# Gate preparation in six chunks of 128 columns, key products ahead of the spread of rows, more filler matmuls in two rounds

## The edit

Gates come in six parts of 128 columns. Parts 0 and 1 are worked out before the rounds; part c+1 is worked out in the odd round 2c-1 by VectorE (`gates`, after that round's `weights`), its high parts are copied by ScalarE in round 2c, and its low parts follow on VectorE in round 2c ahead of that round's `weights`. Before, one part of 512 columns was scanned ahead of round 0's `weights`, finished after it, and its low parts came after round 1's. Some memsets go from VectorE to GpSimd, or ahead of the gates' arrival, and one copy to ScalarE. On GpSimd the key products of a round come ahead of `spread_rows` for two rounds later. `warm`, which issues n unused matmuls (two instructions each in the trace), goes from 4 to 6 in round 0 and from 4 to 12 in round 1. The small gate tiles shrink, and some share space with later tiles.

```diff
-        part = [slice(0, P), slice(P, 2 * P), slice(2 * P, S)]
+        part = [slice(P * p, P * p + P) for p in range(NC)]
...
         @block.gpsimd
+            pool.memset(u_s[64:96], 0.0).then_inc(u_zero, 1)
+            pool.memset(g_r[0:32].bitcast(F32), 0.0).then_inc(u_zero, 1)
...
-                if b == 0 and c < 3:
+                if b == 0:
                     pool.wait_ge(g_done, c + 1)
...
-                if hf + 2 < NHF:
-                    spread_rows(hf + 2)
                 if c < NC - 1:
                     ...
                         pool.tensor_tensor(kw_s[:, b, a], k_nat(c, b, a), ...).then_inc(kw_ready, 1)
+                if hf + 2 < NHF:
+                    spread_rows(hf + 2)
...
         @block.scalar
+            act.activation(const_s[64:P, 2 * P:2 * P + 10], const_s[0:64, 2 * P:2 * P + 10], ACT.Copy)\
+                .then_inc(const_two, 1)
...
                     if hf == 0:
                         gates_high(1)
-                        parities(2)
-                    if hf == 1:
-                        gates_high(2)
+                        parities(2, NC)
...
+                if b == 0 and 2 <= c + 1 < NC:
+                    gates_high(c + 1)
...
         @block.vector
+            dve.memset(st_b[32:64, :], 0.0)
+            dve.memset(out_b[32:64, :], 0.0).then_inc(out_cleared, 1)
             dve.wait_ge(gates_in, 16)
+            def gates(p):
+                if p:
+                    link(dve.tensor_copy(m_s[:, 0:1], m_s[:, P:P + 1]))
+                link(dve.tensor_tensor_scan(m_s[:, 1:P + 1], f_in[:, part[p]], i_in[:, part[p]],
+                                            m_s[:, 0:1] if p else GBIG, ALU.add, ALU.max))
+                dve.tensor_tensor(i_in[:, part[p]], i_in[:, part[p]], m_s[:, 1:P + 1], ALU.subtract)\
+                    .then_inc(i_ready, 1)
+                link(dve.tensor_tensor(g_s[:], f_in[:, part[p]], m_s[:, 0:P], ALU.add))
+                link(dve.tensor_tensor(g_s[:], g_s[:], m_s[:, 1:P + 1], ALU.subtract))
+                ...
+                dve.tensor_tensor_scan(g_cum[:], cut[:], g_s[:], 0.0, ALU.mult, ALU.add).then_inc(gcum_ready, 1)
+                ...
+                dve.tensor_tensor(u_s[64:80], i_in[:, part[p]], g_cum[:], ALU.subtract).then_inc(u_ready, 1)
...
-            maxima(1)
-            forget_gates(1)
-            gate_sums(1)
-            key_gates(1)
-            dve.memset(st_b[32:64, :], 0.0)
-            dve.memset(out_b[32:64, :], 0.0).then_inc(out_cleared, 1)
-            maxima(2)
+            gates(1)
...
+                if i % 2 == 0 and 2 <= i // 2 + 1 < NC:
+                    gates_low(i // 2 + 1)
                 if i < NHF:
                     weights(i, 0)
                     weights(i, 1)
...
                 if i == 0:
                     gates_low(1)
-                    keys_low(1)
-                    forget_gates(2)
-                    gate_sums(2)
-                    key_gates(2)
-                if i == 1:
-                    gates_low(2)
-                    keys_low(2)
+                if i % 2 == 1 and 2 <= (i + 3) // 2 < NC:
+                    gates((i + 3) // 2)
...
         @block.tensor
                 if i < 2:
-                    warm(4)
+                    warm(6 + 6 * i)
```

More of the change, by code:

```diff
@@ L85, in mixture_kernel @@
         den = sb(att, "den", [P, 2, 8])
[L87 to L94, removed]
+        g_cum = sb(att, "g_cum", [16, P])
+        cut = sb(att, "cut", [16, P])
+        m_s = sb(att, "m_s", [16, P + 1])
         e_t = sb(att, "e_t", [P, 4, P])
@@ L101, in mixture_kernel @@
         l_max = sb(att, "l_max", [P, NL])
+        with ExitStack() as gt:
+            kept_x = sb(gt, "kept_x", [P, 7, DM])
+            fi = sb(gt, "fi", [16, 2, S])
         x_s = sb(att, "x_s", [P, NT, DM])
@@ L134, in mixture_kernel @@
         u_ready = sem("u_ready")
+        u_zero = sem("u_zero")
         ident_in = sem("ident_in")
@@ L236, in mixture_kernel @@
         d_q = num_t[:, 0:3, :]
+        u_s = l_q[:, NL - 1, :]
+        g_s = st_tmp[0:16].rearrange("p h d -> p (h d)")[:, 0:P]
         token = lambda hf: (hf % 2) * NC + hf // 2
@@ L264, in nat_here @@
             eng.wait_ge(nat_in[c % 2], 16 * (c // 2 + 1))
-        part = [slice(0, P), slice(P, 2 * P), slice(2 * P, S)]
-        part_of = lambda c: min(c, 2)
+        part = [slice(P * p, P * p + P) for p in range(NC)]
         def place(n):
@@ L399, in _ @@
                 pool.memset(qk_s[32:64, slot, 0], 0.0).then_inc(pool_zero, 1)
+            pool.memset(u_s[64:96], 0.0).then_inc(u_zero, 1)
+            pool.memset(g_r[0:32].bitcast(F32), 0.0).then_inc(u_zero, 1)
             pool.wait_ge(pool_zero, 2)
+            pool.wait_ge(u_zero, 2)
             pool.wait_ge(const_two, 1)
@@ L466, in _, with parities @@
             act.wait_ge(const_in, 16)
-            def parities(p):
-                n = part[p].stop - part[p].start
-                act.activation(gu[0:64, :, part[p]], mark[0:64].unsqueeze(2).to_broadcast([64, 2, n]),
+            act.activation(const_s[64:P, 2 * P:2 * P + 10], const_s[0:64, 2 * P:2 * P + 10], ACT.Copy)\
+                .then_inc(const_two, 1)
+            def parities(p0, p1):
+                n = P * (p1 - p0)
+                act.activation(gu[0:64, :, P * p0:P * p1], mark[0:64].unsqueeze(2).to_broadcast([64, 2, n]),
                                ACT.Copy).then_inc(gu_marks, 1)
@@ L473, in gates_high @@
                 act.wait_ge(gcum_ready, p + 1)
-                act.activation(g_r[0:16, part[p]], g_cum[:, part[p]], ACT.Copy).then_inc(gr_hi, 1)
+                if p == 0:
+                    act.wait_ge(u_zero, 2)
+                act.activation(g_r[0:16, part[p]], g_cum[:], ACT.Copy).then_inc(gr_hi, 1)
                 act.wait_ge(u_ready, p + 1)
                 for a in range(2):
-                    act.activation(gu[64:96, a, part[p]], u_s[64:96, part[p]], ACT.Copy,
+                    act.activation(gu[64:96, a, part[p]], u_s[64:96], ACT.Copy,
                                    scale=mark[64:96, a:a + 1]).then_inc(gu_hi, 1)
-            parities(0)
+            parities(0, 1)
             act.activation(g_x[32:64].rearrange("p b r t -> p (b r) t"),
@@ L484, in _ @@
             gates_high(0)
-            parities(1)
+            parities(1, 2)
             act.activation(marks[0:64], const_s[0:64, 2 * P + 10:CONST], ACT.Copy).then_inc(marks_ready, 1)
@@ L518, in _ @@
                         gates_high(1)
-                        parities(2)
-                    if hf == 1:
-                        gates_high(2)
+                        parities(2, NC)
                     if c >= 1:
-                        if hf == 2:
-                            act.wait_ge(gu_done, 6)
                         act.wait_ge(spread_ready, hf - 1)
@@ L648, in _ @@
             link(dve.memset(cut[:], 1.0))
[L649 to L652, removed]
+            dve.memset(cut[:, 0:1], 0.0)
+            link(dve.memset(m_s[:, 0:1], 0.0))
+            dve.memset(st_b[32:64, :], 0.0)
+            dve.memset(out_b[32:64, :], 0.0).then_inc(out_cleared, 1)
             dve.wait_ge(gates_in, 16)
             f_in, i_in = fi[:, 0, :], fi[:, 1, :]
-            cuts = cut[:].rearrange("p c t -> p (c t)")
@@ L657, in maxima @@
[L657 to L666, removed]
-                    .then_inc(i_ready, 1)
-                link(dve.tensor_tensor(g_s[:, now], f_in[:, now], m_s[:, last], ALU.add))
-                link(dve.tensor_tensor(g_s[:, now], g_s[:, now], m_s[:, now], ALU.subtract))
@@ L671, in gate_sums @@
[L671 to L676, removed]
+            def gates(p):
[4 more added lines that the diff above has]
+                dve.tensor_tensor(i_in[:, part[p]], i_in[:, part[p]], m_s[:, 1:P + 1], ALU.subtract)\
+                    .then_inc(i_ready, 1)
+                link(dve.tensor_tensor(g_s[:], f_in[:, part[p]], m_s[:, 0:P], ALU.add))
+                link(dve.tensor_tensor(g_s[:], g_s[:], m_s[:, 1:P + 1], ALU.subtract))
+                if p == 0:
+                    link(dve.memset(g_s[:, 0:1], 0.0))
+                dve.tensor_tensor_scan(g_cum[:], cut[:], g_s[:], 0.0, ALU.mult, ALU.add).then_inc(gcum_ready, 1)
@@ L677, in key_gates @@
                 dve.wait_ge(gcum_ready, p + 1)
                 dve.wait_ge(i_ready, p + 1)
-                dve.tensor_tensor(u_s[64:80, part[p]], i_s[:, part[p]], g_cum[:, part[p]], ALU.subtract)\
-                    .then_inc(u_ready, 1)
+                if p == 0:
+                    dve.wait_ge(u_zero, 2)
+                dve.tensor_tensor(u_s[64:80], i_in[:, part[p]], g_cum[:], ALU.subtract).then_inc(u_ready, 1)
             def gates_low(p):
                 dve.wait_ge(gr_hi, p + 1)
-                dve.tensor_tensor(g_r[32:48, part[p]], g_cum[:, part[p]], g_r[0:16, part[p]], ALU.subtract)\
+                dve.tensor_tensor(g_r[32:48, part[p]], g_cum[:], g_r[0:16, part[p]], ALU.subtract)\
@@ L685, in gates_low @@
```

(17 more changed lines are left out.)

## The program it belongs to

```python
def _attn_ref(q, k, v, i_gate, f_gate, o_gate):
    ...
    for t in range(S):                                    # S = 768
        m_new = np.maximum(f_gate[:, :, t] + m, i_gate[:, :, t])
        f_stab = np.exp(f_gate[:, :, t] + m - m_new)
        i_stab = np.exp(i_gate[:, :, t] - m_new)
        m = m_new
        C = f_stab * C + i_stab * outer(v_t, k_t)
        n = f_stab * n + i_stab * k_t
        y_t = sigmoid(o_t) * (C @ q_t) / max(|n . q_t|, 1)
# then: x = y as (1536, 320); x = soft mixture of 8 experts (x); out = mixture of 4 experts (x)
```

## Where the time went without the edit

| | |
|---|---|
| median of 3 runs | 347.09 us (342.44 to 347.86) |
| profiled execution, its own time | 345.95 us |
| its span in the profile | 344.5 us |
| busy share of the span | PE 93%, DVE 52%, ACT 40%, POOL 28% |
| granted TensorE clock by slices of 8.6 us, first five | 0.9, 0.9, 0.5, 0.5, 0.7 |
| same, slices from 43 us to the end | 0.9 to 1.0 (one, at 103 us, 0.8 or so) |
| DVE busy from 62 to 70 us | 6.21 of 8.00 us |
| last attention round's matmuls end | about 91 us |

### Profiler output for the unedited kernel

The page is one execution under the profiler, slowest core; times in us unless marked ns, Lnnn a source line. Parts: engine busy times, 40 slices in busy tenths (PEclk is TensorE's granted clock), DMA queues, the critical chain, the costliest instruction groups (busy, mean ns, idle before and its releaser), DMA issues.

```text
span 344.5 us, 6657 instructions
## 1 busy us (share of the span) xinstructions
PE 319.9 (93%) x2660; PEld 275.3 (80%) x2660; DVE 178.0 (52%) x344; ACT 138.4 (40%) x288; POOL 95.0 (28%) x108
## 2 busy tenths in 40 slices
PE   4559998999898999799999999999999999999995
PEld 4437866876663436699999999999999999999995
DVE  7995587676633204645353536353535353544533
ACT  5453535464222306535434334534334444332231
POOL 5376466651000004004414204414204424100000
PEclk9955799999998999999999999999999999999999
DMA  6999989998563999992000000000000000002112
GB/s 156 314 301 250 301 273 258 294 263 262 178 181 96 339 326 347 316 320 91 2 0 0 2 0 4 0 2 0 2 0 0 2 0 2 0 3 76 44 34 77
DMA packets 20886, 44.06 MB, mean 128 GB/s; under 512 B 1736, under 2 KB 15752, under 8 KB 20376
## 3 DMA queue, kind: packets, MB, share of 16 engines
q1 hardware_dynamic: 19880, 37.05, 36.2%
q10 hardware_dynamic: 976, 6.59, 6.3%
HBM read 41.67 MB, written 1.97 MB: 127 GB/s over the span
## 4 chain that ended last, share of the span: by engine, by line
PE 69%; DVE 4%; issue 1%; ACT 1%; DVEq 0%; ACTq 0%
PE psum L1171 17%; PE psum L1172 16%; PE psum L1173 16%; PE psum L1156 6%; PE psum L1087 4%; PE psum L1109 3%; PE psum L915 1%; PE psum L1142 1%; PE psum L1144 1%; DVE w_lo L882 1%; PE psum L1101 1%; DVE c_t L833 1%; PE psum L1147 0%; PE psum L1063 0%; DVE x_s L744 0%
## 5 line engine op out<-in xcount | busy, mean ns | idle before, releaser
L1171 PE MATMUL psum<-w_hi,h_hi 128*128 128x320 f32 x384 | 120.0, 312 | 1.2 <-DVE h_lo L892 1.2
L892 DVE SCALAR_TENSOR_TENSOR h_lo<-psum,h_hi 128x512 fp32r<-128x512 f32 x96 | 66.3, 691 | 104.0 <-ACT h_hi L618 104.0
L1172 PE MATMUL psum<-w_lo,h_hi 128*128 128x320 f32 x384 | 118.9, 310 | 0.0
L1173 PE MATMUL psum<-w_hi,h_lo 128*128 128x320 f32 x384 | 118.6, 309 | 0.0
L618 ACT ACTIVATE h_hi<-psum 128x512 fp32r<-128x512 f32 x96 | 57.3, 597 | 115.7 <-PE psum L1156 115.7
L1171 PEld LDWEIGHTS psum<-w_hi,h_hi 128*128 128x128 f32 x384 | 72.1, 188 | 4.1 <-DVE h_lo L892 3.9
L1172 PEld LDWEIGHTS psum<-w_lo,h_hi 128*128 128x128 f32 x384 | 72.1, 188 | 3.5
L1173 PEld LDWEIGHTS psum<-w_hi,h_lo 128*128 128x128 f32 x384 | 72.4, 188 | 0.0
L1156 PE MATMUL psum<-c_t,g_mix 128*128 128x512 f32 x96 | 37.7, 394 | 0.5 <-DVE g_mix L861 0.5
L454 POOL TENSOR_TENSOR w_lo<-ring,w_hi 128x320 fp32r<-128x320 f32 x24 | 21.0, 876 | 50.5 <-ACT w_hi L597 50.5
L448 POOL TENSOR_TENSOR w_lo<-ring,w_hi 128x512 fp32r<-128x512 f32 x12 | 15.3, 1296 | 62.0 <-ACT w_hi L573 62.0
(11 more groups left out here) (151 smaller groups left out, 373.4 us busy)
## 6 DMA issues: line engine op xcount, KB each, us to landing
ring<-in_w2a SPq DMA_DIRECT2D x14, 640.0 KB, 17.3
ring<-in_w1a SPq DMA_DIRECT2D x7, 1024.0 KB, 20.6
ring<-in_w2b SPq DMA_DIRECT2D x8, 640.0 KB, 11.7
ring<-in_w1b SPq DMA_DIRECT2D x4, 1024.0 KB, 11.4
nat_s<-in_nat ACTq DMA_DIRECT2D x4, 968.0 KB, 10.1
qk_s<-in_qk_t ACTq DMA_DIRECT2D x8, 320.0 KB
nat_s<-in_nat SPq DMA_DIRECT2D x2, 968.0 KB, 11.2
out<-acc SPq DMA_DIRECT2D x12, 160.0 KB, 2.0
```

The costliest lines, as they stand in the source:

```text
L892: dve.scalar_tensor_tensor(out=h_lo[:, i % HB], in0=bank[i % 2][:], scalar=0.0, in1=h_hi[:, i % HB], op0=ALU.max, op1=ALU.subtract)\
L1171: pe.matmul(o, hi, w2_hi[:, f, :], start=(f == 0), stop=False)
L1172: pe.matmul(o, hi, w2_lo[:, f, :], start=False, stop=False)
L1173: ins = pe.matmul(o, lo, w2_hi[:, f, :], start=False, stop=(f == FT - 1))
```

## On the chip

The kernel now needs 2.6% more time.

The changed kernel takes 354.52 us (353.52 to 355.19) where the kernel before takes 347.04 us: ratio 1.026, 95% interval 1.016 to 1.036. That is slower, by 7.5 us (the interval leaves open whether by more than 2%); 344.5 was forecast, and the time lies above the range. The profiled execution spans 353.0 us against 344.5. Some executions of a kernel take over 1.5% longer than its fastest; the ratios leave these out, the medians do not.

What follows compares the result with a forecast made beforehand. No engine was taken as full for long: the rounds are a loop between TensorE and VectorE. 347.1 less 9.6 (start 4.6, clock 5.0) plus 7.0 for gates gave 344.5 us, 8 times in 10 between 338.5 and 350.

Steps and rivals of the forecast that it cites:

- a loss of 1.8 us for each pair: Rounds, gate work on VectorE: each pair of rounds loses 1.8 us, 7 us in all over four pairs.
- The price of the work: Inside the rounds: a gate chunk 3.5 us and its low parts 1.39 us, up to 4.9 us per pair, four times.
- VectorE's idle share of the middle rounds: Middle rounds: VectorE idle for 1.79 of 8 us, taken as about 2.6 us of a pair of 11.8 us.
- The start: Up to round 1's weights: they start near 18.4 us instead of 23.03, paced by the filler, 4.6 us earlier.
- The cause named: Before round 1's weights: 512 gate columns in VectorE's way and key products behind the spread of rows; 4.6 us.
- The clock at the start: Slow rounds from round 1's to 3's weights: filler bridges idle time, the clock stays up, about 5.0 us come back.
- The strongest way to slower: Middle rounds: VectorE becomes the bound, each pair loses 3.8 us, 15 us in all, 352.5 us; slower by over 2%: 0.08.
- the strongest rival: Rounds, GpSimd: key products ahead of the spread of rows make the rounds longer; raised in the experiments, no chance given.
- what follows the last round only shifts: Behind the last round: the part after it only shifts with the rounds; no gain or loss of its own forecast.

## Afterwards

### Why the prediction was wrong

The main cause of the outcome is the gate work that VectorE now does inside the rounds. With that work left out (and ScalarE's copies that hang on it), the time from round 1's weights to round 9's fell from 66.2 to 50.8 us, and the changed kernel took 340.2 us instead of 354.5: the work costs some 14 us, more than the 7.5 by which the kernel became slower.

1. **The step that failed: "a loss of 1.8 us for each pair" of rounds** (from one odd round's weights to the next odd round's). Measured between the weights of rounds 3 and 9 a pair lost 5.2 us (17.0 us on average instead of 11.8). The price of the work was right: 4.9 us forecast for a chunk of gates and its low parts, 5.0 us found (36.28 to 39.50 and 43.72 to 45.52 us). Wrong was how much of it would hide. The forecast took VectorE's idle share of the middle rounds, 1.79 of 8 us, as idle time of a whole pair that the work could fill. But all of the work stands between an odd round's weights and the next even round's, and there the trace of before shows only one longer wait of VectorE, ahead of the query product. It was 0.50, 1.38 and 1.28 us in the three stretches; the rest is a chain of its own instructions (trace of the kernel before; in brackets the wait and what ended it):

```profile
42.52 1.58 DVE L770 TENSOR_TENSOR q_e<-qk_s,e_t 104x512 f32<-104x512 f32 x1 [0.50 <-ACT e_t L528]
...
54.19 0.69 DVE L770 TENSOR_TENSOR q_e<-qk_s,e_t 104x512 f32<-104x512 f32 x1 [1.38 <-issue]
...
66.78 0.69 DVE L770 TENSOR_TENSOR q_e<-qk_s,e_t 104x512 f32<-104x512 f32 x1 [1.28 <-issue]
```

So 5.0 less 1.1 us on average, about 4 us, had to come out, and these stretches grew by 3.6 us each (in the first the query product itself became shorter, 0.69 instead of 1.58 us). Which of VectorE's waits the new work meets had to be read, not the sum of its idle time.

2. **What the forecast left out: the loss sets off a second one on TensorE.** While VectorE worked on gates, TensorE waited, between the weights of rounds 3 and 4 in pieces of 2.0, 0.5 and 1.5 us, and what followed ran at about half rate: the granted clock from even to odd weights was 0.64 to 0.66 against 1.00 before, and these stretches grew by 1.6 us each. With unused matmuls put into these waits the clock stayed at 1.00 in two of three such stretches, they fell by 1.7 and 1.3 us, and the kernel took 351.4 us; in the third a wait of 1.81 us was left, and the clock fell to 0.74. The Trainium skill, page "TensorE: Matmul & The Clock Gate", section "HAM oscillation", describes a loop that starts every pass at half rate after a wait for its data; the trace agrees, with a clock of about 0.65 in each second round, though the wait here is for VectorE.

3. **The start: round 1's weights at 18.4 us, 4.6 us earlier, were forecast; they came at 19.82, 3.2 us earlier.** The cause named was half right. From round 0's weights to round 1's the kernel took 5.7 us instead of 8.8, with TensorE busy throughout, and it took 5.7 us with GpSimd's old order too. With the old three parts, but the new order on GpSimd and the longer filler, it took 9.1 us, and VectorE was busy for 8.9 of them. So the 512 columns were what held these weights up; the key products' place behind the spread of rows was not. The 1.4 us that are missing lie ahead of round 0's weights. There the two matmuls of the exponents and 12 filler instructions took 1.19 and 2.61 us; in the run without gate work in the rounds, which has the same instructions up to there, they took 0.70 and 1.50 us, and round 1's weights started at 18.24. Why they were slower stays open: the profile shows a granted clock of 1.00 for both.

4. **The clock at the start: 5.0 us were to come back, 1.6 us did** (from round 1's weights to round 3's 15.3 us instead of 16.8). That such a gain is there was right: with the old three parts, but the longer fillers and GpSimd's new order, the same stretch took 13.4 us, and without gate work in the rounds 12.7. But the chunk of gates in round 1 made a new wait behind the filler: TensorE waited 2.19 us for VectorE at 24.4 us, and the clock was 0.66 from 28.7 to 35.1 us. And what is gained at the start need not last: the run with three parts lost 2.4 us between rounds 5 and 7, where the clock fell to 0.79 behind a wait of TensorE of 1.64 us (0.93 before), and took 346.1 us, the same as the kernel before.

5. **The strongest way to slower was named**: VectorE as the bound of the middle rounds, 3.8 us for each pair, 352.5 us. That is what happened, with 3.6 us of each pair from VectorE and 1.6 more from the clock; it was given a chance of 0.08. The forecast had evidence for it: the low parts stand directly ahead of the weights that end the stretch, with no wait of VectorE between the two.

GpSimd's order, the strongest rival, is not the cause: with the old order put back, all else as changed, a pair of rounds took 17.0 us, as in the changed kernel, and the time was 357.7 us, no shorter.

The forecast also took it that what follows the last round only shifts. It took 2.1 us less in the changed kernel, and in the run with GpSimd's old order 4.3 us more than that; most of the difference lies in the experts' first matmuls, 48 of which took 4.78, 3.20 and 5.82 us in the three, the last at a granted clock of 0.50. Why the clock differs there stays open.

What stays open besides: how much of the loss hangs on the work's place and how much on its amount. With the low parts moved behind the weights, odd to even stretches fell by 1.9 us and two of three pairs by as much, so the place counts. But the third pair grew by 1.4 us, since the read of the logits then stood behind the low parts and TensorE waited 4.79 us for it; the stretch from round 2's weights to round 3's grew by 2.5 us at a clock of 0.50, and the kernel took 354.1 us, the same as the change. Other places for the chunk were not tried.

### What to carry to other kernels

Work that is cut into pieces and moved into a loop was paid for here except where a piece met a wait of its engine on that very stretch: 3.6 of 5.0 us came out. Take the idle time between the two instructions that bound the stretch, not the engine's mean. Ask then what the late engine makes wait: TensorE came back at about half its rate after waits of 2.0, 0.5 and 1.5 us, so one loss was followed by a second. And measure the best case first: the same kernel with the moved work left out shows what the rest of the change gains (5.4 us here) before the work's cost is counted.

### What the runs showed of the hardware

The same small VectorE instruction was longer where GpSimd worked beside it. In the changed kernel the addition on 16 x 128 took 0.27 us at 10.05 us, before GpSimd's mask began, and 0.71 us in a round while the mask ran (36.52 to 37.99 us):

```profile
10.05 0.27 DVE L668 TENSOR_TENSOR st_tmp<-fi,m_s 16x128 f32<-16x128 f32 x1
...
36.52 1.47 POOL L428 TENSOR_SCALAR_AFFINE_SELECT d_s<-d_s 128x512 f32<-128x512 f32 x2 [2.82 <-ACT d_s L517]
...
37.42 0.71 DVE L668 TENSOR_TENSOR st_tmp<-fi,m_s 16x128 f32<-16x128 f32 x1
```

A whole chunk took 2.5 us ahead of the rounds (9.16 to 11.66) and 3.2 us within. The Trainium skill, page "SBUF — State Buffer", section "SBUF: two separate sides", says that VectorE and GpSimd take turns at one pair of ports for whole instructions where VectorE's has two inputs in SBUF and GpSimd's reads from it; the trace fits that, but no run here took GpSimd away to show it.
